# Second expert tile's token list worked out on chip; later lists and two-ahead gathers moved to Pool

### Which function is being tuned?

```python
x = causal_block_attention(q, k, v)        # 4 batches, 8 heads, 576 x 64; -> x: 2304 x 512
h = x @ w_in                               # dense feed-forward, 512 -> 2048 -> 512
x = np.where(h > 0, h, np.exp(np.minimum(h, 0)) - 1) @ w_out
do_compute = x @ w_skip > 0                # tokens without it pass through
xc = x[do_compute]
logits = xc @ w_gate                       # 8 experts
e_idx = np.argmax(logits, axis=1)
gate_w = softmax(logits)[arange, e_idx]
for e in range(8):                         # w1: 512 x 1024, w2: 1024 x 512 of each expert
    mask = e_idx == e
    y[mask] = gate_w[mask, None] * (np.maximum(xc[mask] @ w1[e], 0) @ w2[e])
out[do_compute] = xc + y
```

### What does the change do?

While the last block is routed, VectorE compares every token's slot with the 128 slots of the second column of expert 0 and with the first 128 of expert 1 (`mark`), TensorE multiplies these marks by the token numbers (`find`), and VectorE makes tile 1's list from the two results and from what the earlier blocks left in the table (`second_list`). The gather of tile 1 takes that list. Pool, no longer VectorE, copies the table's sections into lists: two before the gather of tile 2, six behind it. From then on a gather is issued two tiles ahead, behind the scatter and not ahead of it. Tile 0's first `turn_h` and its split go between products of its `hidden`, two chunks of `output` come before the second `turn_h`, and the 30 filler transposes are gone. In expert 0, VectorE makes `ht_low` before it copies the next rows.

```diff
...
@@ -1146,8 +1162,9 @@
                         sp.wait_ge(entered[j], 16 * (BLOCKS // 2 - j // TB))
-                    sp.dma_start(early_sb[:, :], table.rearrange("(p c) w -> p c w", p=P)[:, 0, :])\
-                      .then_inc(early_in, 16)
+                    columns = table.rearrange("(p c) w -> p c w", p=P)
+                    sp.dma_start(early_sb[:, 0:2, :], columns[:, 0:2, :]).then_inc(early_in, 16)
+                    sp.dma_start(early_sb[:, 2, :], columns[:, NT, :]).then_inc(early_in, 16)
@@ -1188,6 +1205,11 @@
                                    base=0, pattern=[[1, P]], channel_multiplier=-1).then_inc(const_done, 1)
+                for s in range(TB):
+                    pool.tensor_copy(hot_val[:, s, 0:1], token[:, 0:1]).then_inc(hot_const, 1)
+                    pool.memset(hot_val[:, s, 1:2], float((LAST * TB + s - NT) * P)).then_inc(hot_const, 1)
@@ -1207,10 +1229,12 @@
                     pool.wait_ge(early_listed, 2)
+                elif is_one(t):
+                    pool.wait_ge(second_step, SECOND_STEPS)
                 else:
                     pool.wait_ge(listed, lists)
-                known = isinstance(t, int) and t < 2
+                known = isinstance(t, int) and t < 3
@@ -1218,13 +1242,13 @@
                     pool.wait_ge(in_zeroed, 1)
-                if known:
+                if known and t < 2:
                     for s in range(TB):
                         pool.wait_ge(x2_out[s], 32 * (LAST + t))
                 pool.wait_ge(gather_set, t + 1)
                 hold(pool, held)
                 rows = LAST * NB if is_zero(t) else N
-                ids = tile_ids[:, t:t + 1].bitcast(U32) if known else gather_ids[:, 0:1]
+                ids = second_ids[:, 0:1] if is_one(t) else tile_ids[:, t:t + 1].bitcast(U32) if known else gather_ids[:, 0:1]
@@ -1245,6 +1269,8 @@
                         pool.memset(e_in, 0.0).then_inc(in_zeroed, 1)
+                        pool.iota(hot_at[:, :, :], [[N - P, 2], [1, P]], base=P, channel_multiplier=0,
+                                  allow_small_or_imprecise_dtypes=True).then_inc(hot_const, 1)
@@ -1259,30 +1285,43 @@
                     bounds_check=N - 1, oob_is_err=False).then_inc(scattered, 16)
-            def lists_for(e):
-                return min(e + 2, E) if isinstance(e, int) else E
+            def list_tiles(e):
+                own = 1 if e == 0 else 0
+                at = tiles_of(pool, e)[0] if e else 0
+                cols = slice(e * NT + own, (e + 1) * NT)
+                pool.tensor_copy(tile_ids[:, bass.ds(at + own, NT - own)], table_sb[:, cols, 0]).then_inc(listed, 1)
+                pool.tensor_copy(tile_gw[:, bass.ds(at + own, NT - own)], table_sb[:, cols, 1].bitcast(F32))                    .then_inc(gw_listed, 1)
+                pool.wait_ge(gw_listed, e + 1)
+                pool.wait_ge(listed, e + 1)
             def other(e, i, t):
-                gather(t + 1, lists_for(e))
                 scatter(t - 1)
+                gather(t + 2)
             def first(e, i, t, ask):
-                gather(t + 1, lists_for(e))
                 if not is_zero(t):
                     scatter(t - 1)
+                    gather(t + 2)
                 ask()
             blocks(step)
             for s in range(TB):
                 enter(LAST, s)
+            gather(1)
+            pool.wait_ge(gw_done, 2)
+            pool.wait_ge(table_in, 16)
+            list_tiles(0)
             pool.wait_ge(route, ROUTED)
+            list_tiles(1)
+            gather(2, 2)
+            for listing in range(2, E):
+                list_tiles(listing)
             over_experts(pool, first, other)
             total = all_tiles(pool)
             scatter(total - 1)
             pool.wait_ge(scattered, 16 * total)
-            pool.wait_ge(gathered, 16 * total + 16)
+            pool.wait_ge(gathered, 16 * total + 32)
@@ -1344,6 +1383,33 @@
                                   ALU.is_equal, ALU.mult).then_inc(route, 1)
+            def mark(s):
+                if s == 0:
+                    dve.wait_ge(hot_const, 1 + 2 * TB)
+                dve.tensor_scalar(hot[s], hot_at[:, :, :], slot_f[:, :], None, ALU.is_equal)\
+                   .then_inc(hot_done, 1)
+            def second_list():
+                def chain_second(k, ins):
+                    ins.then_inc(second_step, 1)
+                    dve.wait_ge(second_step, k)
+                dve.wait_ge(hot_found, 1)
+                for c, ps in enumerate((lg_ps, tr_ps)):
+                    dve.tensor_reduce(found[:, c:c + 1], ps[:, 0:2], AX_X, ALU.add).then_inc(second_step, 1)
+                dve.wait_ge(rk_done, NT + 1)
+                chain_second(3, dve.tensor_scalar(first_more, rk_ps[:, 0:1], base_e[:, 0:1], float(P),
+                                                  ALU.add, ALU.is_gt))
+                dve.wait_ge(early_ids_done, 1)
+                chain_second(4, dve.tensor_tensor(either, found, early_ids, ALU.add))
+                chain_second(5, dve.tensor_tensor(apart, either[:, 0:1], either[:, 1:2], ALU.subtract))
+                dve.scalar_tensor_tensor(second_ids[:, :], apart, first_more, either[:, 1:2],
+                                         ALU.mult, ALU.add).then_inc(second_step, 1)
@@ -1361,6 +1427,8 @@
                 made(t, A_STEPS + 2)
+                if t == NT - 1:
+                    mark(s)
@@ -1397,9 +1465,10 @@
                 dve.wait_ge(gw_done, 2)
-                dve.wait_ge(early_in, 16)
-                dve.tensor_copy(tile_ids[:, 0:1], early_sb[:, 0:1]).then_inc(early_listed, 1)
-                dve.tensor_copy(tile_gw[:, 0:1], early_sb[:, 1:2].bitcast(F32)).then_inc(early_listed, 1)
+                dve.wait_ge(early_in, 32)
+                dve.tensor_copy(tile_ids[:, 0:1], early_sb[:, 0, 0:1]).then_inc(early_listed, 1)
+                dve.tensor_copy(tile_gw[:, 0:1], early_sb[:, 0, 1:2].bitcast(F32)).then_inc(early_listed, 1)
+                dve.tensor_copy(early_ids, early_sb[:, 1:3, 0]).then_inc(early_ids_done, 1)
@@ -1460,17 +1529,7 @@
                     list_early()
-            def list_tiles(e, at):
-                own = 1 if e == 0 else 0
-                cols = slice(e * NT + own, (e + 1) * NT)
-                dve.tensor_copy(tile_gw[:, bass.ds(at + own, NT - own)], table_sb[:, cols, 1].bitcast(F32))\
-                   .then_inc(gw_done, 1)
-                dve.tensor_copy(tile_ids[:, bass.ds(at + own, NT - own)], table_sb[:, cols, 0]).then_inc(listed, 1)
-                dve.wait_ge(gw_done, e + 3)
-                dve.wait_ge(listed, e + 1)
-            GW0 = 2 + E
+            GW0 = 2
@@ -1479,9 +1538,10 @@
                 dve.tensor_copy(x_now, e_in).then_inc(now_done, 1)
-            def final(t):
+            def final(e, t):
                 dve.wait_ge(final_done, t + 1)
+                dve.wait_ge(gw_listed, lists_for(e))
@@ -1505,32 +1565,18 @@
                 dve.tensor_copy(x_past, x_now).then_inc(past_done, 1)
-            def row(t):
-                final(t - 1)
+            def finish(e, t):
+                final(e, t - 1)
                 dve.wait_ge(final_done, t + 1)
                 past(t)
-                now(t + 1)
             def first(e, i, t, ask):
                 if is_zero(e):
                     past(0)
-                    ht_low(0, 0)
-                    at = [0, tiles_of(dve, 1)[0]]
-                    dve.wait_ge(table_in, 16)
-                    list_tiles(0, at[0])
-                    list_tiles(1, at[1])
                     ht_low(0, 1)
-                    at += [tiles_of(dve, listing)[0] for listing in range(2, E)]
-                    for listing in range(2, E // 2):
-                        list_tiles(listing, at[listing])
                     now(1)
-                    for listing in range(E // 2, E - 2):
-                        list_tiles(listing, at[listing])
                     xt_low(1)
-                    for listing in range(E - 2, E):
-                        list_tiles(listing, at[listing])
@@ -1540,7 +1586,8 @@
                         w2_low(e, i, j)
-                    row(t)
+                    finish(e, t)
+                    now(t + 1)
@@ -1551,8 +1598,13 @@
                     ht_low(t - 1, 1)
-                row(t)
-                ht_low(t, 0)
+                finish(e, t)
+                if is_zero(e):
+                    ht_low(t, 0)
+                    now(t + 1)
+                else:
+                    now(t + 1)
+                    ht_low(t, 0)
@@ -1562,9 +1614,16 @@
             xt_low(0)
-            for s in range(TB):
-                choose(LAST, s)
-                assign(LAST, s)
+            choose(LAST, 0)
+            assign(LAST, 0)
+            mark(0)
+            choose(LAST, 1)
+            assign(LAST, 1)
+            choose(LAST, 2)
+            mark(1)
+            assign(LAST, 2)
+            ht_low(0, 0)
+            second_list()
...
@@ -1726,11 +1785,12 @@
```

(51 more changed lines are left out.)

### Where does the old version spend its time?

How to read it: one execution, slowest core, us unless ns; L and a number is a source line. 1 busy time by engine, 2 the same in 40 slices (tenths; PEclk the granted TensorE clock), 3 DMA queues, 4 the chain that set the end, 5 groups by cost and what they waited for, 6 DMA issues and landing times.

```text
span 782.3 us, 15660 instructions
## 1 busy us (share of the span) xinstructions
PE 759.3 (97%) x5214; PEld 641.8 (82%) x5215; DVE 522.8 (67%) x1328; ACT 347.9 (44%) x830; POOL 244.7 (31%) x238
## 2 busy tenths in 40 slices
PE   6999999999999999999999999999999999999995
PEld 5777777688899888888988988898877777878883
DVE  5888888854427974984797598436756997467342
ACT  5888888644322313223222222223443784446231
POOL 4988877845501201210121021000112132222211
PEclk9999999999999999999999999999999999999998
DMA  9666667561522112101210200501433997174000
GB/s 165 146 150 160 162 156 191 152 193 55 158 86 88 52 54 92 52 21 52 70 42 0 91 22 28 215 1 62 136 116 101 332 339 278 49 242 141 34 15 9
DMA packets 101062, 88.17 MB, mean 113 GB/s; under 512 B 63812, under 2 KB 78532, under 8 KB 100880
## 3 DMA queue, kind: packets, MB, share of 16 engines
q1 hardware_dynamic: 95584, 81.89, 35.2%
q0 software_dynamic: 3056, 5.00, 1.9%
q10 hardware_dynamic: 2368, 0.59, 0.4%
HBM read 72.26 MB, written 18.34 MB: 116 GB/s over the span
## 4 chain that ended last, share of the span: by engine, by line
PE 87%; ACT 4%; DVE 3%; issue 2%; POOL 2%; DMA 1%; DVEq 0%; SPq 0%; POOLq 0%; ACTq 0%
PE out_ps L1777 12%; PE h_ps L1777 12%; PE h_ps L1778 12%; PE h_ps L1779 12%; PE out_ps L1779 12%; PE out_ps L1778 12%; PE o_ps L695 5%; PE s_ps L679 3%; ACT prob L542 3%; PE t_ps L599 2%; PE out_ps L1913 1%; ACT pt L526 1%; PE s_ps L674 1%; POOL qk_lo L355 1%; PE lg_ps L1828 1%
## 5 line engine op out<-in xcount | busy, mean ns | idle before, releaser
L1602 ACT ACTIVATE ex<-h_ps 128x384 f32<-128x384 f32 x96 | 47.2, 491 | 272.5 <-PE h_ps L1779 272.5
L1777 PE MATMUL h_ps<-xt_hi,wi_hi 128*128 128x384 f32 x384 | 131.8, 343 | 0.0
L1778 PE MATMUL h_ps<-xt_lo,wi_hi 128*128 128x384 f32 x384 | 129.8, 338 | 0.0
L1779 PE MATMUL h_ps<-xt_hi,wi_lo 128*128 128x384 f32 x384 | 129.7, 338 | 0.0
L1425 DVE TENSOR_SCALAR ex<-ex 128x384 f32<-128x384 f32 x96 | 37.8, 394 | 130.9 <-ACT ex L1602 129.4
L1777 PE MATMUL out_ps<-wo_hi,gt 128*128 128x512 f32 x288 | 114.6, 398 | 0.0
L1779 PE MATMUL out_ps<-wo_hi,gt 128*128 128x512 f32 x288 | 113.9, 395 | 0.0
L1778 PE MATMUL out_ps<-wo_lo,gt 128*128 128x512 f32 x288 | 113.3, 393 | 0.0
L542 ACT ACTIVATE prob<-s_ps,negmax 128x128 f32<-128x128 f32 (+2 forms) x144 | 77.7, 553 | 13.6 <-DVE negmax L400 12.8
L1303 DVE CUSTOM_DVE_ANT_0 x2t<-x,w_raw 128x512 bf16<-128x512 f32 x108 | 82.8, 808 | 0.4
L1193 POOL TENSOR_TENSOR xt_lo<-x_raw,xt_hi 128x384 fp32r<-128x384 f32 x20 | 28.3, 1416 | 158.0 <-ACT xt_hi L1619 157.8
(11 more groups left out here) (187 smaller groups left out, 1622.8 us busy)
## 6 DMA issues: line engine op xcount, KB each, us to landing
w_raw<-in_moe_w_dram SPq DMA_DIRECT2D x56, 512.0 KB, 4.7
raw_qk<-in_q_dram SPq DMA_DIRECT2D x32, 144.0 KB, 3.4
attn_t<-attn_sb SPq DMA_DIRECT2D x16, 288.0 KB, 2.2
x_raw<-attn_t SPq DMA_DIRECT2D x24, 192.0 KB, 2.7
w_raw<-recip_rows SPq DMA_DIRECT2D x48, 96.0 KB, 2.9
out_dram<-x SPq DMA_DIRECT2D x18, 256.0 KB, 2.1
x_rows<-x SPq DMA_DIRECT2D x18, 256.0 KB, 2.6
v<-in_v_dram SPq DMA_DIRECT2D x32, 128.0 KB, 3.0
```

What stands on the lines that cost most here:

```text
L1602: act.activation(ex[:, f % 2], h_ps[:, f % 2, 0:NB], ACT.Exp).then_inc(ex_done, 1)
L1777: pe.matmul(dst, stat[0], mov[0], start=start, stop=False, skip_group_check=True)
L1778: pe.matmul(dst, stat[0], mov[1], start=False, stop=False, skip_group_check=True)
L1779: return pe.matmul(dst, stat[1], mov[0], start=False, stop=stop, skip_group_check=True)
```

### What were the times without the change?

| | before |
|---|---|
| time, median of three runs | 784.87 us |
| span of the profiled execution | 782.3 us |
| PE busy | 759.3 us (97%) |
| DVE / ACT / POOL busy | 522.8 / 347.9 / 244.7 us |
| chain that ended last, share of PE | 87% |
| granted clock from 560 to 608 us, in each slice of 4 us | 1.00 |
| tiles of experts: rows copied to x_now | 16, from 567.6 to 764.5 us |

### What was predicted before the run?

TensorE was taken to set the time from the expert stage's start, by when tile 1 starts. 4.3 us gained, less 0.4 for six products and 0.3 taken back, gave 3.6 us: 781.2 us, between 779.5 and 783.9.

### Did it help?

New time over old: 1.0046, so close to no change.

The change made the kernel slower: 789.45 us (median of six, 788.70 to 789.97) against 785.35 us (median of six, 784.41 to 785.79; three of the six are the runs behind the 784.87 us known ahead of the change). The ratio is 1.0046, with a 95% interval of 1.0031 to 1.0060. The profiled execution's span is 787.5 us, against 782.3.

A forecast was written before the change was run, and what follows sets the result against it.

The forecast's parts named there:

- the new list would be in time: Ahead of tile 1: list done near 583.3, rows copied at 587.0 to 587.4, just ahead of turn_x near 587.9.
- the filler's 3.28 us and the 1.0 us around `ht_low`: On TensorE ahead of tile 1's first product: filler removed and ht_low at 583.54 covered by products, 4.3 us.
- The six small products for the new list: Added on TensorE ahead of tile 1: estimated cost 0.4 us, leaving tile 1 to start about 3.9 us earlier.
- The list copies on Pool overlap tile 1 and cost PE nothing: On Pool during tile 1: moving the list copies there was to cost TensorE no time.
- the 0.3 us taken back: After tile 1: tile 2's rows copied behind a later ht_low and w1 splits, one more semaphore per tile's end, 0.3 us.
- The way in which it could end slower: At tile 1: late list or second gather saves nothing, halved clock adds 4 us, 789 us; chance of slower 0.10.

### Why was the prediction wrong?

The forecast was 781.2 us, 3.6 us faster than the 784.87 us known of the kernel before; the changed kernel took 789.45 against 785.35, a ratio of 1.0046. The main cause is the order of work on Pool. The change put six lists of two copies each, 9.1 us of Pool's time (591.49 to 600.62), in a row between the gather of tile 2 and the small copy of tile 0's scatter list, `scatter_ids`. VectorE's `final` of tile 0 waits for that copy, and the copy of tile 2's rows stands behind `final` in VectorE's program. VectorE waited 6.01 us, TensorE idled 5.26 us ahead of the turn of tile 2 (the transposes of its rows), and its granted clock was 0.50 until 609 us. With the scatter list's copy moved ahead of the six lists that idle time was 0.35 us.

Point by point:

- That the new list would be in time was right, by a narrow margin. From the list's end to the copy of tile 1's rows the forecast had at most 3.7 us; it took 4.5 us (584.46 to 588.96), since the gather was issued only 1.16 us behind the list. The rows still came 20.01 us behind tile 0's, against 23.72 us before, and TensorE turned them at 589.45 with no idle time ahead.
- That the filler's 3.28 us and the 1.0 us around `ht_low` would be gained was right: forecast 3.9 us earlier for tile 1's first product, measured 3.99 us. The six small products for the new list, put at 0.4 us by an estimate that no row of the trace before supports, took about 0.35 us of TensorE's timeline (580.53 to 580.82 and 582.73 to 582.79).
- "The list copies on Pool overlap tile 1 and cost PE nothing" is the step that failed. Pool's time was free, but not its order: the scatter list behind the copies is awaited by VectorE, and through it by TensorE. Only semaphore waits and program order join the two, so a sum of busy times does not show it. The semaphore to look for is `scatter_set` in `final`, which the kernel before waited for as well; there Pool made the list at 594.25, right behind tile 2's gather, and nothing waited for it.
- The term that this step left too small is the 0.3 us taken back for a later copy of tile 2's rows and for one more semaphore at each tile's end. Up to the turn of tile 2 the loss was 5.44 us. The semaphore that was added, `gw_listed`, cost nothing at tile 0: `gw_past`, the copy behind it, ran at 594.80, right behind the splits of w1.
- The way in which it could end slower was named by its kind, idle TensorE and then a low clock, but put at the wrong place: it was not tile 1's list or gather that came late, but tile 2's copy, behind a gather that had landed. That its 789 us is close to the measured time is luck: it was nothing gained and 4 us for the clock, where 3.99 us were gained, 5.44 us lost to the wait and 2.23 us behind it.

The account from tile 0's copy to the last tile's: 3.99 us gained at tile 1, 5.44 us lost up to the turn of tile 2 (it came 32.79 us behind tile 0's copy before, 600.42 less 567.63, and 34.24 after, 603.19 less 568.95), and the remaining 2.23 us behind it. The last is the clock: with 44 filler transposes put into the idle stretch the turn did not move, the clock stayed at 1.00, and this path became 2.43 us shorter (787.38 us, ratio 1.0015). So about seven tenths of what was lost is the wait, and three tenths the clock behind it. The missing filler alone did not lower the clock: with Pool's work reordered as below it stayed at 1.00 from 584 to 628 us, with no filler. The Trainium skill, TensorE: Matmul & The Clock Gate, section "What's actually happening", has two rates for the array's clock, full and half, and the half for an idle array; the trace agrees, with 1.00 before the idle stretch and 0.50 behind it.

That most of the forecast gain was there is shown by reordering Pool's work alone. With two of the six lists, tile 0's scatter list, its scatter and the gather of tile 3 ahead of the other four lists, the kernel ran at 0.9960 of the one before (0.9942 to 0.9979), some 3.1 us faster, and its path from tile 0 to the last tile was 3.22 us shorter. Moving the scatter list alone ahead of all six was not enough: 0.9988 (0.9975 to 1.0002). There TensorE waited only 0.35 us ahead of tile 2, but in the profiled run the gather of tile 3, behind the same lists, was issued at 606.88 us, and TensorE waited 1.93 and 1.08 us for what followed from it. That gather also landed late: 7.4 us behind its issue, with the DMA engines 0.95 busy, mostly with weights, against 2.7 us when it was issued at 599.88, ahead of the four lists, with them 0.08 busy. With the scatter list behind three of the six the ratio was 0.9955 (0.9939 to 0.9972); whether that order or the one with the lists in two parts is the faster stays open, as their intervals overlap.

### What carries over to other kernels?

Before work is moved to an idle engine, list what that engine's next instructions are awaited for: Pool, at 32% busy, held TensorE up for 5.26 us here by the order of its queue. Put a small copy that another engine waits for, and the next gather, ahead of bulk work that has time; an earlier gather can also land ahead of the weights' traffic (2.7 against 7.4 us here). Filler that keeps TensorE's clock up can go once its wait is gone, but check that the wait hasn't moved one tile on.

### What did the runs show of the hardware?

A copy of 128x18 elements on Pool took 0.20 us as a rule, but 1.16 and 1.18 us at 591.49 and 592.61, while VectorE ran three splits of weights there (3.49 us from 591.38); with the scatter list first, its copy of one column took 1.14 us beside those splits, against 0.19 us at 600.62 in the changed kernel, where VectorE was waiting. The Trainium skill, SBUF — State Buffer, section "Who interferes with whom", says that a VectorE instruction with two inputs in SBUF contends with a GpSimd instruction that reads SBUF; these splits have two such inputs, and the trace agrees. By an estimate from these copies it lengthened the row of lists by some 2 us. Between two lists Pool also stood 0.77 us each time, so that a list of two copies took 1.1 us.
